# A fused attention and two-layer expert kernel: the first block of layer 1 multiplied in plain float32 from unsplit operands

## The diff under test

Block 0 of group 0 no longer uses split operands. `plain_hidden` multiplies `xraw` by `wraw` directly, in float32, with one matmul where `three` issued three; it takes the chunks in the order 1, 2, 0 and waits for `wA_loaded[0]`, `y_evac` and `p3_moved[c]` instead of `x_ready` and `wA_lo`. `plain_project` multiplies `hB` by `wraw` once `max2` says that the second maximum is done. So `hidden_hi` and `hidden_lo` of this block are left out. The weights of block 0 are still needed, split, by group 1: they are now split last, cast by ACT in block 4 and subtracted by DVE in block 5. In each block f of group 0 from 0 to 4, ACT casts the weights of block f + 2 (of block 0, where f is 4) right behind `copy_w1` and ahead of the attention's places, not at the block's end. DVE makes `kd` of step 4 ahead of `x_low`.

```diff
+            def plain_hidden(which, t):
+                if which == 0:
+                    pe.wait_ge(wA_loaded[0], 16)
+                for c in (1, 2, 0):
+                    if which == 0:
+                        pe.wait_ge(y_evac, Q0)
+                        pe.wait_ge(p3_moved[c], 32)
+                    last = nc.tensor.matmul(h_b[which][:, 0:t], wA_at(wraw, 0, which, c), xraw[:, c, 0:t],
+                                            start=(c == 1), stop=(c == 0))
+                last.then_inc(h_ready, 1)
+            def plain_project(t):
+                pe.wait_ge(max2, 1)
+                for d in range(KC):
+                    last = nc.tensor.matmul(y_b[d][:, 0:t], wA_at(wraw, 0, 3, d), hB[:, 0, 0:t], start=True, stop=False)
+                last.then_inc(acc_done, 1)
             def hidden(g, f, which):
                 n, t = F1 * g + f, SIZES[g] * C
+                if n == 0:
+                    plain_hidden(which, t)
+                    return
                 if which == 0:
                     wait(pe, h_copied, n)
-                    if g == 0:
-                        pe.wait_ge(wA_lo, f + 1)
+                    if n <= F1:
+                        pe.wait_ge(wA_lo, n)
...
-                    if f == 0 and which == 0:
+                    if which == 0 and (f == 0 or n == 1):
                         pe.wait_ge(x_ready, KC * g + c + 1)
...
             def project(g, f):
                 t = SIZES[g] * C
-                pe.wait_ge(h_lo, F1 * g + f + 1)
+                if F1 * g + f == 0:
+                    plain_project(t)
+                    return
+                pe.wait_ge(h_lo, F1 * g + f)
...
+                    if g == 1:
+                        act.wait_ge(h_ready, 3)
...
+                    if g == 0 and f + 1 < F1:
+                        wA_high((f + 2) % F1)
                     slot_work(f, "w1")
                     slot_work(f, "w2")
-                    hidden_hi(g, f)
+                    if F1 * g + f > 0:
+                        hidden_hi(g, f)
                     slot_work(f, "w3")
                     slot_work(f, "out")
-                    if g == 0 and f + 2 < F1:
-                        wA_high(f + 2)
...
-                if q == 1:
-                    wA_high(0)
...
+            def wA_low(f):
+                dve.wait_ge(wA_hi, 3 * (f if f > 0 else F1))
...
-                            if g == 0 and f + 1 < F1:
-                                wA_low(f + 1)
+                            if g == 0:
+                                wA_low((f + 1) % F1)
                             maximum(g, f, 1)
...
-                            if (f, "out") not in work:
+                            if (f, "out") not in work and F1 * g + f > 0:
                                 hidden_lo(g, f)
...
-                if q == 2:
-                    wA_low(0, (0, 2))
-            wA_low(0, (2, 3))
+            prep(Q0)
             x_low(0)
-            prep(Q0)
             sum_current(SIZES[0])
             prep(Q0 + 1)
```

More of the change, by code:

```diff
@@ L880, in hidden_lo @@
                 t = SIZES[g] * C
-                dve.wait_ge(h_hi, F1 * g + f + 1)
+                dve.wait_ge(h_hi, F1 * g + f)
                 nc.vector.tensor_tensor(hl[:, f % 2, 0:t], hB[:, f % 2, 0:t], hh[:, f % 2, 0:t].bitcast(F32),
@@ L893, in slot_work @@
                     prep(q + 2)
[L895 to L902, removed]
+            def wA_low(f):
+                dve.wait_ge(wA_hi, 3 * (f if f > 0 else F1))
+                cut = slice(f * W1F, (f + 1) * W1F)
+                nc.vector.tensor_tensor(Wl[:, cut], wraw[:, cut], Wh[:, cut].bitcast(F32), ALU.subtract).then_inc(wA_lo, 1)
             def group(g, tail=None):
```

## What the kernel has to compute

```python
for t in range(S):
    cur = einsum('bhd,bhe->bhde', u * kt, vt)
    y[:, :, t] = einsum('bhd,bhde->bhe', rt, state + cur)
    state = w * state + einsum('bhd,bhe->bhde', kt, vt)
x = y as 3072 tokens x 384
h = maximum(maximum(x @ w1, x @ w2), x @ w3)      # 384 -> 768
x = h @ w_out                                     # 768 -> 384
xn = x / sqrt(mean(x * x) + 1e-6) * rms_g
g = xn @ w_gate                                   # 384 -> 1536
out = (silu(g) * (xn @ w_val)) @ w_out2           # 1536 -> 384
```

## The kernel as it stood

| | us |
|---|---|
| median of 3 runs | 858.25 (857.54 to 859.04) |
| the profiled execution's own time | 862.17 |
| its span in the trace | 860.4 |
| PE busy in the span | 845.8 (98%) |
| DVE, ACT, POOL busy | 355.9, 307.0, 145.9 |
| mean granted clock of PE | 0.998 of full speed |

### Profiler output for the unedited kernel

How to read it: one execution, slowest core, us unless ns; L and a number is a source line. 1 busy time by engine, 2 the same in 40 slices (tenths; PEclk the granted TensorE clock), 3 DMA queues, 4 the chain that set the end, 5 groups by cost and what they waited for, 6 DMA issues and landing times.

```text
span 860.4 us, 13472 instructions
## 1 busy us (share of the span) xinstructions
PE 845.8 (98%) x5318; PEld 696.0 (81%) x5318; DVE 355.9 (41%) x645; ACT 307.0 (36%) x659; POOL 145.9 (17%) x142
## 2 busy tenths in 40 slices
PE   8889899999999999999999999999999999999998
PEld 6689887777877877788888888888888888888886
DVE  6775644544444444344324322522432252343221
ACT  3554433433334333244444323232332323233212
POOL 4633423323233230012334000000000000000000
PEclk9999999999999999999999999999999999999999
DMA  7622331311312310211211000000000000000000
GB/s 257 220 78 86 118 101 53 114 53 53 114 53 69 99 53 1 83 38 56 73 56 37 1 37 1 1 37 1 0 37 0 0 0 37 0 0 37 1 1 37
DMA packets 43286, 45.00 MB, mean 52 GB/s; under 512 B 3520, under 2 KB 37376, under 8 KB 43232
## 3 DMA queue, kind: packets, MB, share of 16 engines
q1 hardware_dynamic: 43136, 44.21, 16.4%
q10 hardware_dynamic: 96, 0.05, 0.0%
HBM read 38.35 MB, written 4.72 MB: 50 GB/s over the span
## 4 chain that ended last, share of the span: by engine, by line
PE 93%; DVE 2%; ACT 2%; issue 2%; DMA 1%; SPq 0%; DVEq 0%; ACTq 0%
PE h_b L438 12%; PE h_b L439 11%; PE h_b L440 11%; PE h2y_b L438 9%; PE h2y_b L439 8%; PE h2y_b L440 8%; PE y_b L439 6%; PE y_b L438 6%; PE y_b L440 6%; PE at_b L439 3%; PE at_b L438 3%; PE at_b L440 3%; PE at_b L401 3%; PE at_b L424 3%; ACT A L617 1%
## 5 line engine op out<-in xcount | busy, mean ns | idle before, releaser
L438 PE MATMUL h_b<-xh,Wh 128*128 128x512 f32 (+1 forms) x360 | 136.8, 380 | 5.0 <-DVE Wl L900 2.6
L439 PE MATMUL h_b<-xl,Wh 128*128 128x512 f32 (+1 forms) x360 | 133.6, 371 | 0.0
L440 PE MATMUL h_b<-xh,Wl 128*128 128x512 f32 (+1 forms) x360 | 133.1, 370 | 0.0
L769 ACT CAST hh<-hB 128x512 fp32r<-128x512 f32 x72 | 44.7, 621 | 163.4 <-DVE hB L1040 161.0
L764 ACT ACTIVATE hA<-h_b 128x512 f32<-128x512 f32 x72 | 43.1, 598 | 125.3 <-PE h_b L440 125.2
L617 ACT ACTIVATE A<-ident,cur 128x128 f32<-128x128 f32 x192 | 61.3, 391 | 72.3 <-DVE cur L828 51.9
L439 PE MATMUL y_b<-hl,Wh 128*128 128x512 f32 (+1 forms) x228 | 86.3, 379 | 0.0
L438 PE MATMUL y_b<-hh,Wh 128*128 128x512 f32 (+1 forms) x228 | 86.3, 378 | 0.0
L440 PE MATMUL y_b<-hh,Wl 128*128 128x512 f32 (+1 forms) x228 | 86.1, 378 | 0.0
L438 PEld LDWEIGHTS h_b<-xh,Wh 128*128 128x128 f32 x360 | 68.4, 190 | 19.1 <-issue 6.7
L1040 DVE TENSOR_TENSOR hB<-h2y_b,hA 128x512 f32<-128x512 f32 x36 | 24.9, 692 | 137.3 <-PE h2y_b L440 137.3
(11 more groups left out here) (152 smaller groups left out, 1547.1 us busy)
## 6 DMA issues: line engine op xcount, KB each, us to landing
kbuf<-in_kT SPq DMA_DIRECT2D x24, 256.0 KB, 3.3
rbuf<-in_rT SPq DMA_DIRECT2D x24, 256.0 KB, 4.1
knbuf<-in_k SPq DMA_DIRECT2D x24, 192.0 KB, 2.6
vbuf<-in_v SPq DMA_DIRECT2D x24, 192.0 KB, 3.9
x<-in_wA SPq DMA_DIRECT2D x6, 768.0 KB, 7.8
rnbuf<-in_r SPq DMA_DIRECT2D x22, 192.0 KB, 2.4
out_t<-xraw SPq DMA_DIRECT2D x5, 768.0 KB, 3.6
wst<-in_gv SPq DMA_DIRECT2D x6, 384.0 KB, 3.1
```

The lines of the kernel that those rows point to most:

```text
L438: nc.tensor.matmul(bank[:, 0:n], hi, xhi, start=first, stop=False)
L439: nc.tensor.matmul(bank[:, 0:n], hi, xlo, start=False, stop=False)
L440: return nc.tensor.matmul(bank[:, 0:n], lo, xhi, start=False, stop=last)
L769: nc.scalar.copy(hh[:, f % 2, :], hB[:, f % 2, :]).then_inc(g_hi, 1)
```

## A guess before measuring

PE bounds the kernel (busy 845.8 of 860.4 us), so gains lie where it waits or runs slowly: 1.3 - 0.25 + 1.41 + 1.67 + 1.54 = 5.7 us off 858.25 gives 852.6 us, range 851.3 to 855.4.

## On the chip

Run time went down by 0.7%.

| | before | after |
|---|---|---|
| median, 4 runs each (us) | 858.43 (857.54 to 859.04) | 852.67 (852.33 to 853.26) |
| ratio of after to before, with its 95% interval | | 0.993 (0.9912 to 0.9948) |
| the profiled execution's own time, its span | 862.17, 860.4 | 852.33, 850.5 |

The change is 5.8 us faster by the medians (4.5 to 7.6 us by the ratio's interval); 5.7 were forecast, and 852.67 us lies beside the 852.6 predicted. A second set, of 6 runs of the change beside 19 of before, gave 853.76 us against 858.65 and a ratio of 0.9946 (0.9932 to 0.9961), 4.9 us by the medians. So a part of the agreement to 0.1 us is luck. The two profiled executions are 9.8 us apart, and that has to be explained first.

A forecast was written before the change was run, and what follows sets the result against it.

The forecast's parts named there:

- chain of block 0: Block 0: DVE's `x_low`, `cur`, diagonals and mask, PE's attention place, then `wA_low(1)`; block 1 at 34.2, 1.3 us won.
- `cur` for step 6: DVE in block 1: starts at 36.0, or 36.2 if POOL is late, as `hidden_lo` is gone.
- wait for `take_y`: Block 1, ahead of `scores(6)`: PE's wait of 1.41 us goes, with 0.4 us to spare.
- the one ahead of block 2: PE's wait for `Wl` of block 2, 1.67 us: goes, since cast and subtraction finish earlier.
- the 0.57 us ahead of block 4: PE's pause of 0.57 us ahead of block 4 stays: its chain starts with block 3's attention place and doesn't change.
- the covers of `wA_low(0)` and the loads: Block 0's subtraction (1.75 us, block 5) hides behind 4.4 us of PE work; weight loads land before ACT needs them.
- The price of a plain matmul: Plain products on PE: 0.44 us per matmul of 256 columns, against 0.36 for `three`; bounds 0.24 and 0.70 us.
- The rival of loads that are not hidden: Plain products on PE: weight loads precede their columns, 0.70 us a matmul, gain 3.4 us, 854.9 us; chance 0.08.
- The term of 1.54 us for the clock: Block 2: without the pauses PE keeps the upper clock, so 6.09 us becomes 4.55; 1.54 us won.
- 1.3 us for the start: Group 0's start: block 1 begins at 34.2 instead of 35.50; 1.3 us won, between 0.9 and 1.7.
- The profiled execution: Whole kernel: the profiled execution's 862.17 us less 5.7 us gives 856.5 us.

The follow-up runs named there:

- the dummies: Kernel before, with 10 dummy matmuls ahead of `scores(6)` and 12 behind `attend(5)` to fill PE's two pauses: 859.64 us, ratio 1.0006.
- casts early only: Kernel before, with ACT casting block f + 2's weights right behind `copy_w1`, products in block 0 still split: 856.32 us, ratio 0.9966.
- plain only: Changed kernel, with ACT's casts back at the end of each block, block 0's too: 859.01 us, ratio 0.9996.

## Looking back

### Why the prediction was right, and where it was not

**The positions were right.** Counted from the small moves, the forecast and the trace of the change:

| PE begins | forecast (us behind the moves of before, 23.59) | measured |
|---|---|---|
| the first plain matmul | 27.1: 3.5 | 3.5 |
| block 1 | 34.2: 10.6 | 10.7 |
| `scores(6)` | 38.9: 15.3 | 15.45 |
| block 2 | 40.6: 17.0 | 17.1 |
| block 3 | 45.1: 21.5 | 21.5 |

The chain of block 0 held: a mask that sets the pace, PE asking for it ahead of time (by 0.4 us forecast, 0.68 measured). `cur` for step 6 waited 0.17 us for POOL and began 12.5 us behind the moves, where 12.4 to 12.6 were forecast. The start of block 1 is right by two errors that cancel. The forecast let the subtraction of block 1 set it, from 8.5 us behind the moves and for 2.1 us. It began at 8.8 us, took 1.74 us and was done at 30.43; what set block 1, at 30.66, was PE's own attention place behind the mask (1.6 us from 29.05). The wait for `take_y` and the one ahead of block 2 went; the 0.57 us ahead of block 4 and the covers of `wA_low(0)` and the loads held.

**The price of a plain matmul** was taken as 0.44 us, and it is 0.43 us. The tile `xraw` in the trace of the change shows the matmuls of `w1` and `w2` (`h_b`), and the loads (PEld) and matmuls of `w3` (`h2y_b`):

```profile
L450 PE MATMUL h_b<-xraw,x x12: 379/379/483, 23.5 to 26.7; 128*128 128x256 f32 x12
...
L450 PEld LDWEIGHTS h2y_b<-xraw,x x6: 190/190/190, 26.7 to 27.8; 128*128 128x128 f32 x6
L450 PE MATMUL h2y_b<-xraw,x x6: 379/379/379, 26.9 to 28.0; 128*128 128x256 f32 x6
```

The six matmul records of `w3` start at 26.9 to 28.0 (26.911 and 27.990 by the records themselves). These are five steps of 0.216 us, and a matmul has two records. Where a plain stretch follows the attention, its first record is 0.10 us longer (0.48 against 0.38), so the six of `w2` take 26.91 - 25.51 = 1.40 us. The rival of loads that are not hidden (0.70 us) is refuted. The loads of `w3` start 0.2 us ahead of their matmuls, when the matmul of the record before starts, and take 0.19 us. If PE did nothing else during a load, 0.03 us of each 0.22 us would be left for 256 columns, for which a float32r matmul needs 0.12 us. So the rule of the Trainium skill ("TensorE: Matmul & The Clock Gate", Part 3, The mechanism), by which a load overlaps only on other row groups, doesn't hold for these full arrays. The price of 0.43 us is 3.6 times the 0.12 us of one float32r matmul. That is near the four passes that the Trainium skill ("FP8 and Floating Point Precision", TensorE Precision Notes) gives for true FP32; what a pass is in the two records, the traces don't show.

**The term of 1.54 us for the clock was wrong in its cause.** The prediction put the whole difference between 6.09 us for block 2 and 4.55 us for block 1 down to the low clock. The kernel before, profiled again, has the high clock and a block 2 of 6.10 us. What was removed is a wait for `Wl` of block 3, behind the chain of 6.1 us over ACT and DVE. The size came out right because the low clock and that wait fill the same time: the next block can't begin before its subtraction. That the change cut this chain as well, by putting the casts ahead of the attention, was not in the prediction's reason for this term, so its size was luck. The sum would have been wrong for a change that only kept the clock up: with the dummies nothing was gained.

**The baseline was an unlucky execution.** The sum was made on a profile that comes to block 4 1.2 us later than the second (1.41 us of wait for `take_y` where that has 0.53, and 0.33 us ahead of block 1 where that has none). On the first profile the change is worth 5.9 us to block 4, on the second one 4.7 us. The terms of 1.3 us for the start and 1.41 us for `take_y` measure 1.2 and 1.41 us against the first profile, and 0.8 and 0.53 us against the second. I took the terms from the one profile and used them for the median; the two sets of medians, 5.8 and 4.9 us, lie between 4.7 and 5.9. So 5.7 may be somewhat high, inside what the range allowed.

**The profiled execution** was forecast at 856.5 us and came at 852.33. The gain was taken off its time as if the start-up were fixed; the start-up alone moved by 3.7 us.

### What to carry to other kernels

Where an engine runs slowly or stands still, look at what the next step waits for before a slow clock is given a price: if its input is ready only at the end of that time, the clock costs nothing. Put work that nobody waits for right behind the instruction that frees its engine, and ahead of the ones that wait: casts in such places, ahead of the attention's diagonals, brought 2.4 us, as much as the plain products or more (1.2 us by the trace, 2.2 by the medians). A cheap way around a split (one plain matmul of 0.43 us in place of three of 0.12) can pay at the start of a pipeline, where the split itself is late: without the early start 1.2 us of the change's gain went. What the missing `hidden_hi` and `hidden_lo` of block 0 and the earlier `kd` gave by themselves wasn't tried.

### What the runs showed of the hardware

- A plain float32 matmul of 128x128 by 256 columns leaves two records, each with its own weight load, 0.22 us apart; a float32r matmul of that shape takes 0.12 us. Plain costs 1.2 times as much as the three float32r products that it replaces (0.43 against 0.36 us), and needs no casts and subtractions.
- In the start-up PE works at the lower level of its clock for a different time in each execution. The same twelve dummies took 2.97 to 5.47 us in the ten traces, and the small moves came between 19.9 and 23.6 us. The times of before ranged from 857.1 to 862.1 us in 31 runs; how much of that is the start-up isn't shown, but in the traces it is as large as most changes here, and a mark behind the start-up takes it out.
- Two pauses of 1.41 and 1.67 us stood ahead of a fall of the clock in one execution of before; pauses of 0.53, 1.67 and 1.56 us in the next, and of 1.57 and 1.56 us in "plain only", brought none.
- The same instruction, `wA_low(1)` on DVE, took 2.34 us in one execution of the kernel before and 1.74 us in the next. The prediction took the longer time to come from work of POOL beside it. But in "casts early only" it took 1.74 us with an instruction of POOL beside it from its first half on. What decides wasn't tried.
